# Transfers of K.T, Q.T and V: two blocks of 64 partitions, or every other one of all 128

## The edit

The rows of a pair's two heads alternate: head f has partitions f, f+2, f+4 and so on, for K.T, Q.T and V. Each transfer takes the same 64 rows of HBM and writes them to every other partition. Since an engine's memset can't be confined to every other partition here, the zeros are now written over all 128 partitions, and a load waits on SyncE until the zeros of its slot are there. GpSimd clears the slots first and makes `ident` after the first two. The probabilities `Pr` lie as keys x 2 heads instead of 2 heads x keys, so that their transpose has the rows in V's order; exp writes them, and the sum reads them, with a stride of two elements.

```diff
--- before.py
+++ after.py
@@ -127,7 +127,7 @@
             KQ4 = sb("KQ4", [P, KQN], F32, first)
             PT = sb("PT", [P, HP, P], F32, first)
             Df = sb("Df", [P, HP, 2, KEYS], F32, first)
-            Pr = sb("Pr", [P, 2, HP, 2, KEYS], F32, first)
+            Pr = sb("Pr", [P, 2, HP, KEYS, 2], F32, first)
             nmax = sb("nmax", [P, 2, HP, 2], F32, first)
             esum = sb("esum", [P, HP, 2, 2], F32, first)
             rsum = sb("rsum", [P, HP, 2], F32, first)
@@ -391,7 +391,7 @@
 
         def kq_half(r, f):
             at = 0 if f == 0 else KN
-            return KQ[r % KS][64 * f:64 * f + 64, at:at + KN + QN]
+            return KQ[r % KS][f:P:2, at:at + KN + QN]
 
 
         def keys_of(r, hp, c):
@@ -399,16 +399,16 @@
             return bass.AP(one.tensor, one.offset, [one.ap[0], [KN + QN, 2], [1, KEYS]])
 
 
-        def kq_none(i, f):
-            return KQ[i][64 * f:64 * f + 64, (1 - f) * (KN + QN):(1 - f) * (KN + QN) + KN]
+        def kq_zeros(i, f):
+            return KQ[i][:, f * (KN + QN):f * (KN + QN) + KN]
 
 
         def v_half(r, f):
-            return Vw[64 * f:64 * f + 64, r % VS, f].rearrange("p c h d -> p (c h d)")
-
-
-        def v_none(i, f):
-            return Vw[64 * f:64 * f + 64, i, 1 - f].rearrange("p c h d -> p (c h d)")
+            return Vw[f:P:2, r % VS, f].rearrange("p c h d -> p (c h d)")
+
+
+        def v_zeros(i, f):
+            return Vw[:, i, f].rearrange("p c h d -> p (c h d)")
 
         block = ctx.enter_context(nc.Block())
 
@@ -418,6 +418,9 @@
             def load_kq(r):
                 if r >= KS:
                     sp.wait_ge(a_s, r - KS + 1)
+                else:
+                    sp.wait_ge(s_clear, r + 1 + min(r, VS))
+                    sp.wait_ge(d_clear, r + 1 + min(r, VS))
                 for f in range(2):
                     sp.dma_start(kq_half(r, f), kq[r, 64 * f:64 * f + 64]).then_inc(s_kq[r % KS], 16)
 
@@ -425,6 +428,9 @@
             def load_v(r):
                 if r >= VS:
                     sp.wait_ge(a_o, r - VS + 1)
+                else:
+                    sp.wait_ge(s_clear, 2 * r + 2)
+                    sp.wait_ge(d_clear, 2 * r + 2)
                 for f in range(2):
                     sp.dma_start(v_half(r, f), vw[r, 64 * f:64 * f + 64]).then_inc(s_v[r % VS], 16)
 
@@ -617,19 +623,15 @@
 
         @block.gpsimd
         def _(pool):
-            nc.gpsimd.memset(ident[:, :], 0.0).then_inc(s_zero, 1)
+            for i in range(KS):
+                nc.gpsimd.memset(kq_zeros(i, 1), 0.0).then_inc(s_clear, 1)
+                if i < VS:
+                    nc.gpsimd.memset(v_zeros(i, 1), 0.0).then_inc(s_clear, 1)
+                if i == 0:
+                    nc.gpsimd.memset(ident[:, :], 0.0).then_inc(s_zero, 1)
             pool.wait_ge(s_zero, 1)
             nc.gpsimd.affine_select(out=ident[:, :], in_=ident[:, :], compare_op=ALU.not_equal, fill=1.0,
                                     base=0, pattern=[[-1, P]], channel_multiplier=1).then_inc(s_zero, 1)
-            pool.wait_ge(s_zero, 2)
-            for i in range(KS):
-                if i > 0:
-                    pool.wait_ge(s_clear, i + min(i, VS))
-                nc.gpsimd.memset(kq_none(i, 1), 0.0).then_inc(s_clear, 1)
-                if i < VS:
-                    pool.wait_ge(s_clear, 2 * i + 1)
-                    nc.gpsimd.memset(v_none(i, 1), 0.0).then_inc(s_clear, 1)
-            pool.wait_ge(s_clear, KS + VS)
             nc.gpsimd.memset(wg[:, :, :], 0.0).then_inc(s_wgz, 1)
             nc.gpsimd.memset(fold[:, :], 0.0).then_inc(s_zero, 1)
             for c in range(KC):
@@ -700,15 +702,15 @@
 
             def clear(r):
                 pool.wait_ge(a_exp, r + 1)
-                p = Pr[:, r % 2].rearrange("p h f n -> p (h f) n")
+                p = Pr[:, r % 2].rearrange("p h n f -> p h (n f)")
                 if r % G == 0:
 
-                    none, base, sign = p[:, :, 0:LEFT], -CHUNK, 1
+                    none, base, sign = p[:, :, 0:2 * LEFT], -CHUNK, 1
                 else:
 
-                    none, base, sign = p[:, :, KEYS - RIGHT:KEYS], QUAD - CHUNK - 1, -1
+                    none, base, sign = p[:, :, 2 * (KEYS - RIGHT):2 * KEYS], QUAD - CHUNK - 1, -1
                 nc.gpsimd.affine_select(out=none, in_=none, compare_op=ALU.is_ge, fill=0.0, base=base,
-                                        pattern=[[0, HEADS], [0, none.shape[2]]],
+                                        pattern=[[0, HP], [0, none.shape[2]]],
                                         channel_multiplier=sign).then_inc(a_pad, 1)
 
 
@@ -849,9 +851,6 @@
             def scores(r):
                 at = KQ[r % KS]
                 pe.wait_ge(s_kq[r % KS], 32 * (r // KS + 1))
-                if r < KS:
-                    pe.wait_ge(s_clear, r + 1 + min(r, VS))
-                    pe.wait_ge(d_clear, r + 1 + min(r, VS))
                 if r > 1:
                     pe.wait_ge(a_sub, r - 1)
                 for hp in range(HP):
@@ -874,9 +873,6 @@
             def weigh_v(r):
                 pe.wait_ge(a_ptc, r + 1)
                 pe.wait_ge(s_v[r % VS], 32 * (r // VS + 1))
-                if r < VS:
-                    pe.wait_ge(s_clear, 2 * r + 2)
-                    pe.wait_ge(d_clear, 2 * r + 2)
                 if r > 1:
                     pe.wait_ge(a_on, r - 1)
                 for hp in range(HP):
@@ -1132,7 +1128,8 @@
                 if r > 1:
                     act.wait_ge(a_pt, r - 1)
                     act.wait_ge(a_sum, r - 1)
-                nc.scalar.activation(Pr[:, r % 2], Df[:, :, :, :], ACT.Exp, scale=SCALE).then_inc(a_exp, 1)
+                nc.scalar.activation(Pr[:, r % 2].rearrange("p h n f -> p h f n"), Df[:, :, :, :], ACT.Exp,
+                                     scale=SCALE).then_inc(a_exp, 1)
 
             def copy_pt(r):
                 act.wait_ge(a_pt, r + 1)
@@ -1480,7 +1477,8 @@
                 dve.wait_ge(a_exp, r + 1)
                 if edge(r):
                     dve.wait_ge(a_pad, edges_to(r))
-                nc.vector.tensor_reduce(esum[:, :, :, 0], Pr[:, r % 2], AX.X, ALU.add).then_inc(a_sum, 1)
+                nc.vector.tensor_reduce(esum[:, :, :, 0], Pr[:, r % 2].rearrange("p h n f -> p h f n"), AX.X,
+                                        ALU.add).then_inc(a_sum, 1)
                 dve.wait_ge(a_sum, r + 1)
 
                 nc.vector.tensor_reduce(rsum[:, :, :], esum[:, :, :, :], AX.X, ALU.add).then_inc(a_den, 1)
@@ -1540,9 +1538,9 @@
                                         ALU.subtract).then_inc(x_lo2, 1)
 
             for i in range(KS):
-                nc.vector.memset(kq_none(i, 0), 0.0).then_inc(d_clear, 1)
+                nc.vector.memset(kq_zeros(i, 0), 0.0).then_inc(d_clear, 1)
                 if i < VS:
-                    nc.vector.memset(v_none(i, 0), 0.0).then_inc(d_clear, 1)
+                    nc.vector.memset(v_zeros(i, 0), 0.0).then_inc(d_clear, 1)
             nc.vector.memset(esum[:, :, :, 1], EPS).then_inc(a_den, 1)
             dve.wait_ge(a_den, 1)
             maxima(0)
```

## The computation

```python
def _attn_ref(q, k, v, mem_k, mem_v):
    B, H, S, D = q.shape                    # 4, 8, 768, 64
    chunk, left_ctx, right_ctx = (32, 16, 8)
    n_mem = mem_k.shape[2]                  # 8
    scale = 1.0 / np.sqrt(D)
    for c in range(S // chunk):
        c_start = c * chunk
        c_end = c_start + chunk
        l_start = max(0, c_start - left_ctx)
        r_end = min(S, c_end + right_ctx)
        q_c = q[:, :, c_start:c_end]
        k_full = np.concatenate([mem_k, k[:, :, l_start:r_end]], axis=2)
        v_full = np.concatenate([mem_v, v[:, :, l_start:r_end]], axis=2)
        scores = scale * np.matmul(q_c, k_full.transpose(0, 1, 3, 2))
        scores = scores - np.max(scores, axis=-1, keepdims=True)
        a = np.exp(scores)
        a = a / (np.sum(a, axis=-1, keepdims=True) + 1e-09)
        out[:, :, c_start:c_end] = np.matmul(a, v_full)

def reference(**kwargs):
    attn_out = _attn_ref(**attn_kwargs)
    x = np.ascontiguousarray(attn_out.transpose(0, 2, 1, 3)).reshape(B * S, H * D)
    x = _moe_ref(x=x, **moe_kwargs)         # (x @ w_a) * (x @ w_b) @ w_out
    return _moe2_ref(x=x, **moe2_kwargs)    # gated sum of 8 experts
```

## Baseline

| | before |
|---|---|
| median of three runs | 2572.74 us (2571.33 to 2576.02) |
| the profiled execution | 2577.67 us, span 2574.1 us |
| granted clock of PE, mean | 0.998 |
| PE busy, whole span | 2524.8 us (98%) |
| DVE, ACT, GpSimd busy | 1518.8, 950.0, 1592.3 us |
| DMA moved, mean | 533.53 MB, 207 GB/s |

### Profiler output for the unedited kernel

One profiled execution on the slowest core, in us unless ns is written; L12 is line 12 of the kernel. 1 busy time (PEld: TensorE's weight loads), 2 busy tenths in 40 slices (PEclk: granted clock), 3 DMA queues, 4 the chain that ended last, 5 costly groups with the idle time before them and its releaser, 6 DMA issues.

```text
span 2574.1 us, 33728 instructions
## 1 busy us (share of the span) xinstructions
PE 2524.8 (98%) x12514; PEld 2073.1 (81%) x12514; DVE 1518.8 (59%) x2229; ACT 950.0 (37%) x1574; POOL 1592.3 (62%) x1315
## 2 busy tenths in 40 slices
PE   7799999999999999999999999999999999999999
PEld 5578888888788888888888888888887888888887
DVE  6644544644676555555575666665666666666656
ACT  3443322322434433343333333333344333333333
POOL 2455400200777777777767777777679677777776
PEclk9999999999999999999999999999999999999999
DMA  9955533334366666666666545545555565455453
GB/s 231 271 210 222 211 148 147 148 147 171 136 233 238 257 250 252 246 233 234 249 256 222 218 181 206 212 182 213 194 195 206 196 222 216 184 205 213 181 221 134
DMA packets 122154, 533.53 MB, mean 207 GB/s; under 512 B 9928, under 2 KB 49032, under 8 KB 102792
## 3 DMA queue, kind: packets, MB, share of 16 engines
q1 hardware_dynamic: 121992, 531.39, 56.3%
HBM read 370.82 MB, written 160.53 MB: 206 GB/s over the span
## 4 chain that ended last, share of the span: by engine, by line
PE 91%; DMA 4%; POOL 2%; DVE 1%; SPq 1%; issue 1%; ACT 1%; ACTq 0%; DVEq 0%
PE banks L918 47%; PE banks L1017 22%; PE banks L995 20%; DMA KQ<-in_kq_dram 2%; DMA W<-w_kept 1%; POOL X L697 1%; SPq L422 0%; PE banks L884 0%; PE banks L859 0%; POOL H L815 0%; SPq L429 0%; DVE Y L1652 0%; DVE tmp L1575 0%; ACT X L1188 0%; PE banks L1038 0%
## 5 line engine op out<-in xcount | busy, mean ns | idle before, releaser
L918 PE MATMUL banks<-X,W 128*128 128x512 f32 x5550 | 1395.9, 390 | 7.2 <-POOL X L697 2.4
L918 PEld LDWEIGHTS banks<-X,W 128*128 128x128 f32 x5550 | 1039.1, 188 | 232.7 <-issue 8.2
L815 POOL TENSOR_TENSOR H<-tmp,H 128x512 fp32r<-128x512 f32 x448 | 577.9, 1302 | 309.3 <-ACT H L1400 309.2
L1017 PE MATMUL banks<-H,W2n 128*128 128x512 f32 x2688 | 681.9, 389 | 2.3 <-POOL H L815 2.2
L1652 DVE TENSOR_TENSOR Y<-Y,banks 128x512 f32<-128x512 f32 x752 | 496.8, 683 | 292.5 <-PE banks L1017 292.5
L1017 PEld LDWEIGHTS banks<-H,W2n 128*128 128x128 f32 x2688 | 504.3, 188 | 108.6 <-POOL H L815 3.4
L1400 ACT ACTIVATE H<-tmp 128x512 fp32r<-128x512 f32 x448 | 275.2, 628 | 466.3 <-DVE tmp L1682 242.0
L995 PE MATMUL banks<-W,hid 128*128 128x512 f32 x1536 | 385.1, 389 | 1.1 <-POOL W L669 1.1
L995 PEld LDWEIGHTS banks<-W,hid 128*128 128x128 f32 x1536 | 288.2, 188 | 61.5 <-POOL W L669 1.6
L697 POOL TENSOR_TENSOR X<-Y,X 128x1024 fp32r<-128x1024 f32 x30 | 76.6, 2559 | 375.1 <-ACT X L1188 375.0
L1629 DVE SCALAR_TENSOR_TENSOR Y<-banks,gate,Y 128x512 f32<-128x512 f32 x224 | 167.2, 747 | 166.1 <-PE banks L995 165.0
(11 more groups left out here) (106 smaller groups left out, 1923.6 us busy)
## 6 DMA issues: line engine op xcount, KB each, us to landing
W<-w_kept SPq DMA_DIRECT2D x88, 1792.0 KB, 11.3
W2n<-w2n_kept SPq DMA_DIRECT2D x64, 1536.0 KB, 8.3
w_kept<-W SPq DMA_DIRECT2D x44, 1792.0 KB, 8.0
raw<-in_moe_w_dram SPq DMA_DIRECT2D x64, 512.0 KB, 4.3
w2n_kept<-W SPq DMA_DIRECT2D x32, 1024.0 KB, 7.9
w2n_kept<-tmp SPq DMA_DIRECT2D x64, 512.0 KB, 8.1
W2n<-w2n_kept SPq DMA_DIRECT2D x64, 256.0 KB, 3.0
KQ<-in_kq_dram SPq DMA_DIRECT2D x48, 312.0 KB, 12.3
```

The source lines that it names most:

```text
L815: nc.gpsimd.tensor_tensor(H[:, pos, 1], hidden_at(k, pos), H[:, pos, 0].bitcast(F32), ALU.subtract).then_inc(h_lo, 1)
L918: last = nc.tensor.matmul(into[:, :], W1[:, c % 2, ws, w_slot, kc, :], X[:, pos, xs, kc, :], start=(start and kc == 0 and n == 0), stop=(k ...
L1017: last = nc.tensor.matmul(b_half[pair][half][:, :], W2n[k % 2][:, a, blk, half * P:(half + 1) * P], H[:, h, b, :], start=(q in (0, 5) and ...
```

## Expected

Attention was taken as load-bound; with faster loads, 24 rounds of 3.7 us (89 us), 9 us start and 4 us pauses end it near 102 us, 20.5 gained. Less 1 to 2 for clears: 19 off, 2553.5 us (2544 to 2567).

## Measured

The kernel now needs 1.0% less time.

| | before | after |
|---|---|---|
| median of four runs each, one chip | 2574.36 us (2571.33 to 2576.02) | 2547.61 us (2546.89 to 2548.29) |
| ratio, with its 95% interval | | 0.9897 (0.988 to 0.9915) |
| span of the profiled execution | 2574.1 us | 2545.2 us |
| first 128x512 product (end of the attention stage) | 122.72 us | 95.46 us |
| DMA share and GB/s, 35 to 45 us | 1.06, 241 | 1.03, 391 |

A forecast was written before the change was run, and what follows sets the result against it.

The forecast's parts named there:

- the attention was bound by its loads: Attention stage, until the first 128x512 product at 122.72 us: bound by loads, not PE, with DMA share 1.03 to 1.06.
- The rate for a full share: From 150 to 200 us, transfers over 128 partitions moved 229 GB/s at share 0.59: 388 GB/s for a full share.
- The rate of 300 to 350 GB/s: Expected load rate with alternate partitions in the attention; the 27.9 MB then take 80 to 93 us instead of about 113.
- something else would then end the rounds: Attention rounds after faster loads: PE's four matmul groups take 3.48 us, DVE's six ops 3.1 us.
- the length of a round: Attention rounds after the change: 3.7 us on average, so 24 rounds take 89 us.
- 4 us of pauses: Attention stage: an allowance of 4 us added to the 24 rounds and the start.
- The 3.48 us of a round: PE's attention round as four groups of matmuls: 1.08 + 0.66 + 1.08 + 0.66 us.
- a late round of 4.05 us: Late attention round of the kernel before, its data there: 4.05 us from one scores block to the next.
- The start: Ahead of the attention rounds: 9 us of start, with clears ahead of the loads giving back 1 to 2 us.
- The clears ahead of the loads: Start of the kernel: first load waits for a 0.7 us memset, fifth for clears ending at 8.0; costs 1 to 2 us.
- The strided probabilities: Exp and sum over Pr in the attention rounds: the stride is worth tenths of a us at most.

## Afterwards

### Why the prediction was right

It forecast 19 us off (2553.5 us, range 2544 to 2567); 26.75 us were measured (2547.61 us, ratio 0.9897).

The main cause of the gain is the rate of the loads. With transfers into blocks of 64 neighbouring partitions the attention moved 232 to 275 GB/s in stretches with a full DMA share; with every other of all 128 it moved up to 391 and 410, by the same DMA engines at the same busy share. With the destination of K.T and Q.T alone put back into blocks, one line of the changed kernel, it took 2582.4 us, and the gain was gone; with all in blocks and the new clears and waits kept, 2574.9, against 2572.2 for the kernel before on the same chip. With V and the probabilities alone put back it took 2575.8, against 2571.9 on its chip. With all computation left out, blocks by turns moved 230 GB/s, every other partition 392, all 128 in one transfer 407, and every other partition within one half 240. So it is the reach of a transfer over both halves that counts, not the alternation.

Point by point:

- That the attention was bound by its loads was right: its share was full (1.03 to 1.06) at 237 to 265 GB/s, and once the rate rose, the landings of KQ fell from 12.3 us to 5.2 and left the chain of waits.
- Not all of the time that the slow loads cost was a wait for a landing. In the kernel before PE also paused in the middle of groups of matmuls, which hold no wait: seven such pauses between 28 and 116 us add to 8.1 us, the longest 2.85 us, and the trace names nothing that they waited for. After the change 0.3 us of this is left; with all in blocks and the new clears kept it is back (the longest 2.81 us). The profile has instruction transfers on the same DMA engines, but that these were late is not shown. The idle time also went with a lower granted clock (0.96 on average, against 0.98 after): PE's busy time from the first scores to the first product was 83.1 us before and 76.4 after for the same matmuls. The prediction named neither.
- The rate for a full share was worked out from a stretch with transfers over 128 partitions (229 GB/s at 0.59, so 388), and loads alone then gave 392 to 407. That it came so near is in part luck: of the 10.2 MB issued in that stretch 7.6 were stores out of SBUF, and the attention has loads.
- The rate of 300 to 350 GB/s that was put into the sum was too careful beside that 388, but the sum went by the rounds and not by it. The Trainium skill, in "SBUF — State Buffer", section on the DMA port swizzle, gives 8 of 16 ports for a block of 64 and about 218 against 436 GB/s as asymptotes. The runs agree, with 209 for the low half alone and 407 for all 128; blocks to both halves by turns lay above the figure for one block, at 230 alone and, late in one run of the kernel with all in blocks, at 332.
- That something else would then end the rounds was right. It was PE at first: its rounds took 3.19 us from 21 to 70 us, the four groups of matmuls at 1.01 + 0.59 + 1.01 + 0.59 us with hardly a gap.
- The term that was mis-sized is the length of a round. The sum had 3.7 us for each of 24 rounds plus 4 us of pauses. Measured from the first scores to the first product it was (95.46 - 12.59) / 24 = 3.45 us, pauses included, which is 24 x 0.25 + 4 = 10 us less. Two readings were wrong. The 3.48 us of a round summed four groups by their own durations, which overlap by some 0.07 us each. And a late round of 4.05 us in the kernel before, its data there, was taken as evidence of a slow compute round. Its extra 0.86 us lie in one group, that of the product with V, which was broken in two by one of the pauses:

```profile
114.88 0.64 PE L884 MATMUL banks<-Vw,PT 128*32 128x128 f32 x14
116.00 0.81 PE L884 MATMUL banks<-Vw,PT 128*32 128x128 f32 x18 [0.48 <-issue]
```

- The start was under-priced, the other way. The clears ahead of the loads were put at 1 to 2 us on top of 9. Scores began at 12.59 us instead of at 7.80 in the kernel before, so 4.8 us later. Most of that is not the loads: GpSimd's second step on the identity now ran behind all its clears, at 6.98 us, and PE's warming matmuls waited for it until 7.32. With that step moved ahead of the other clears the scores began at 8.48 us and the first product came 3.33 us earlier (92.13); the total was 2544.9 us, 0.9895 of the kernel before as timed beside it, against 0.9897 for the change, a difference that the intervals don't separate.
- The strided probabilities cost 0.11 us in each exp (627 to 737 ns) and 0.06 us in each sum (676 to 733 ns). Part of the rise is not the stride's own: with the same strides and K.T and Q.T back in blocks exp took 691 ns and sum 689. Of the exps only the first round's is on the chain of waits. The sum is on it while DVE sets the rounds, in about seven of 24: a few tenths of a us, as forecast.
- From 70 to 93 us DVE set the rounds, at 3.87 us each, which the prediction didn't name: between them stand an operand subtraction of 3.20 us (2.40 before) and one of 1.89 us (1.18 before).

Sum of the attention: 10 us gained on rounds and pauses against the forecast, 2.1 us lost at the start (12.6 against 10.5), 7.9 us more in all; 19 + 7.9 = 26.9, against 26.75 measured in the medians and 27.26 at the first product of the two traces.

Left open: with only one of the two kinds of transfers in blocks the kernel's DMA moved 224 to 263 GB/s through most of the stage, as slow as with both, although loads alone moved 283 to 289 in that mix. And with both kinds in blocks one traced execution moved 312 and 332 GB/s from 85 to 105 us.

### What to carry to other kernels

Read GB/s and DMA share together: a full share at a far lower rate per share than another stretch reaches is a sign that the transfers are badly laid, not that the data is too much. Look whether the stretch that you compare with loads or stores, and try the rate with loads alone. Where a tile has two independent sets of 64 rows, lay them so that each transfer reaches both halves of the partitions, and lay all kinds of transfers of the stage so, since one kind left in blocks took the whole gain back here. When a stage stops waiting for its loads, whatever was hidden under them counts: re-read the order of setup work on every engine, above all what the first matmul waits for. And before you take a round of the old kernel as the cost of its computation, look for pauses inside it.

### What the runs showed of the hardware that was not expected

- The loads from HBM ran at 407 GB/s over 18 us with 128 partitions in one transfer, and at 391 and 410 GB/s inside the kernel, on one core. The Trainium skill, in "DMA: Bandwidth & Descriptors", section "Where 436 GB/s comes from", puts the limit of HBM for one core at about 358 GB/s, says that it binds loads from HBM, and yet has 425 GB/s as measured for 16 MB. These runs, with one core at work, lie between the two: 358 did not bind them.
- Low blocks from one queue and high blocks from another, issued at the same time, moved only 291 GB/s.
- Every other partition within one half (32 rows, two slots wide) moved 240 GB/s, hardly more than the 230 of blocks by turns.
- Blocks to both halves by turns moved 230 GB/s alone, but 312 and 332 GB/s from 85 to 105 us in one run of the kernel with all its loads in blocks.
- PE's seven pauses inside groups of matmuls, up to 2.85 us long, all but vanished (8.1 us to 0.3) when the loads got faster.
